# Reordering VectorE, ScalarE and PE in the first two and last four token tiles of the last stage

### What is the reference?

```python
def _moe2_ref(x, w_in, w_out, g_ln):          # x 1536x512, w_in 512x1024, w_out 1024x512
    h = x @ w_in
    h_max = np.max(h, axis=-1, keepdims=True)
    e = np.exp(h - h_max)
    sm = e / (np.sum(e, axis=-1, keepdims=True) + 1e-09)
    solu = h * sm
    mu = np.mean(solu, axis=-1, keepdims=True)
    var = np.mean((solu - mu) ** 2, axis=-1, keepdims=True)
    ln = (solu - mu) / np.sqrt(var + 1e-06) * g_ln
    return (ln @ w_out).astype(np.float32)
```

### Which lines change?

VectorE's work on a tile is cut into pieces (`row_max`, `row_z`, `row_stats`, `row_scaled`). For tiles 0 and 1 the maximum of tile 1 now comes between the statistics of tile 0 and its normalisation, and the `nt_lo` of tile 0 comes ahead of the normalisation of tile 1. The loop of VectorE starts one tile later and the tiles around it are written out. At the end, VectorE makes the `nt_lo` of tile 9 ahead of the softmax of tile 11 and that of tile 10 ahead of the statistics of tile 11; ScalarE rounds tile 9 ahead of the exponentials of tile 11; PE transposes tile 9 ahead of `project` of tile 8, tile 10 ahead of that of tile 9, and tile 11 between the two halves of that of tile 10. No instruction is added or taken away on these engines' data.

```diff
--- before.py
+++ after.py
@@ -776,9 +776,9 @@
             steps(ready, TT // 2 - 2)
             turned_rows_hi(TT - 4, 0)
             exp_row(TT - 2, 0)
+            turned_rows_hi(TT - 3, 1)
             exp_row(TT - 1, 1)
             copy_out(TT - 4, 0, TT // 2 - 2)
-            turned_rows_hi(TT - 3, 1)
             turned_rows_hi(TT - 2, 0)
             copy_out(TT - 3, 1, TT // 2 - 2)
             turned_rows_hi(TT - 1, 1)
@@ -904,9 +904,15 @@
 
 
             def row_softmax(t, r):
+                row_max(t, r)
+                row_z(t, r)
+
+            def row_max(t, r):
 
                 dve.wait_ge(u_full, t + 1)
                 dve.tensor_reduce(t_negmax[:, r:r + 1], bank[:, 2 * r:2 * r + 2, :], AX.XY, ALU.max, negate=True).then_inc(u_max, 1)
+
+            def row_z(t, r):
                 dve.wait_ge(u_exp, t + 1)
                 if not (isinstance(t, int) and (t < 2 or t == TT - 1)):
                     dve.wait_ge(nt_full, t - 1)
@@ -914,6 +920,10 @@
                 dve.tensor_scalar(t_sum_eps[:], t_sum[:, r:r + 1], EPS_SUM, None, ALU.add).then_inc(small_step, 1)
 
             def row_norm(t, r):
+                row_stats(t, r)
+                row_scaled(t, r)
+
+            def row_stats(t, r):
 
                 step0 = SMALL * t
                 z = z_of(t, r)
@@ -928,6 +938,10 @@
                 dve.wait_ge(small_step, step0 + 6)
 
                 dve.tensor_scalar(t_var[:], mean_var[:, 1:2], t_rec2[:, 0:1], EPS_VAR, ALU.mult, ALU.add).then_inc(var_done, 1)
+
+            def row_scaled(t, r):
+                step0 = SMALL * t
+                z = z_of(t, r)
                 dve.wait_ge(rstd_done, t + 1)
                 dve.tensor_tensor(t_scale[:], t_rstd[:], t_rec[:], ALU.mult).then_inc(small_step, 1)
                 dve.wait_ge(small_step, step0 + 7)
@@ -939,22 +953,29 @@
                     dve.tensor_tensor(nt_lo[r][:, c, :], bank[:, turned_bank(t) + c, :], f32(nt_hi[r][:, c, :]),
                                       ALU.subtract).then_inc(nt_lo_done, 1)
 
-            for t in range(2):
-                row_softmax(t, t)
-                row_norm(t, t)
-            with dve.Fori(0, TT // 2 - 2) as j:
-                for r in range(2):
-                    turned_rows_lo(2 * j + r, r)
-                    row_softmax(2 * j + r + 2, r)
-                    row_norm(2 * j + r + 2, r)
-
-            turned_rows_lo(TT - 4, 0)
-            row_softmax(TT - 2, 0)
-            row_norm(TT - 2, 0)
+            row_softmax(0, 0)
+            row_stats(0, 0)
+            row_max(1, 1)
+            row_scaled(0, 0)
+            row_z(1, 1)
+            row_stats(1, 1)
+            turned_rows_lo(0, 0)
+            row_scaled(1, 1)
+            row_softmax(2, 0)
+            row_norm(2, 0)
+            with dve.Fori(0, TT // 2 - 3) as j:
+                for t, r in ((2 * j + 1, 1), (2 * j + 2, 0)):
+                    turned_rows_lo(t, r)
+                    row_softmax(t + 2, r)
+                    row_norm(t + 2, r)
+            for t in (TT - 5, TT - 4):
+                turned_rows_lo(t, t % 2)
+                row_softmax(t + 2, t % 2)
+                row_norm(t + 2, t % 2)
+            turned_rows_lo(TT - 3, 1)
             row_softmax(TT - 1, 1)
-            turned_rows_lo(TT - 3, 1)
+            turned_rows_lo(TT - 2, 0)
             row_norm(TT - 1, 1)
-            turned_rows_lo(TT - 2, 0)
             turned_rows_lo(TT - 1, 1)
 
 
@@ -1111,8 +1132,12 @@
                 mm.then_inc(nt_full, 1)
 
             def project(t, r):
-                pe.wait_ge(o_copied, t + 1)
-                for f in range(FB):
+                project_part(t, r, 0, FB)
+
+            def project_part(t, r, first, end):
+                if first == 0:
+                    pe.wait_ge(o_copied, t + 1)
+                for f in range(first, end):
                     if f % 4 == 0:
                         pe.wait_ge(nt_lo_done, 1 + 2 * t + f // 4 + 1)
                     rows = slice(f % 4 * P, (f % 4 + 1) * P)
@@ -1121,7 +1146,8 @@
                     pe.matmul(bank[:, O0 + r, :], hi, w_h, start=(f == 0), stop=False)
                     pe.matmul(bank[:, O0 + r, :], hi, w_l, start=False, stop=False)
                     mm = pe.matmul(bank[:, O0 + r, :], lo, w_h, start=False, stop=(f == FB - 1))
-                mm.then_inc(o_full, 1)
+                if end == FB:
+                    mm.then_inc(o_full, 1)
 
             pe.wait_ge(x2_split, 2)
             pe.wait_ge(up_split, E_N * FB + FB // 2)
@@ -1142,12 +1168,15 @@
             with pe.Fori(0, TT // 2 - 2) as j:
                 for r in range(2):
                     step(2 * j + r, r)
-            step(TT - 4, 0)
+            turn_rows(TT - 4, 0)
+            hidden(TT - 1, 1)
             turn_rows(TT - 3, 1)
+            project(TT - 4, 0)
             turn_rows(TT - 2, 0)
             project(TT - 3, 1)
+            project_part(TT - 2, 0, 0, FB // 2)
             turn_rows(TT - 1, 1)
-            project(TT - 2, 0)
+            project_part(TT - 2, 0, FB // 2, FB)
             project(TT - 1, 1)
```

### Where does the old version spend its time?

One profiled execution on the slowest core, in us unless ns is written; L12 is line 12 of the kernel. 1 busy time (PEld: TensorE's weight loads), 2 busy tenths in 40 slices (PEclk: granted clock), 3 DMA queues, 4 the chain that ended last, 5 costly groups with the idle time before them and its releaser, 6 DMA issues.

```text
span 906.6 us, 12938 instructions
## 1 busy us (share of the span) xinstructions
PE 887.6 (98%) x4416; PEld 762.9 (84%) x4416; DVE 375.9 (41%) x731; ACT 283.1 (31%) x585; POOL 371.0 (41%) x371
## 2 busy tenths in 40 slices
PE   4999999999999999999999999999999999999998
PEld 3999999999888888888888888888888888788886
DVE  4988898889412121212121211212121213755563
ACT  3888888888311111111010101011111111223222
POOL 4487655663572046602066401167220397411110
PEclk9999999999999999999999999999999999999999
DMA  8666668753340002100012100012100021000001
GB/s 242 170 186 165 186 182 214 196 131 90 91 186 0 0 23 93 70 0 0 0 46 93 46 0 0 0 69 80 36 0 0 0 84 55 12 24 23 12 23 47
DMA packets 25641, 65.22 MB, mean 72 GB/s; under 512 B 5536, under 2 KB 7712, under 8 KB 25480
## 3 DMA queue, kind: packets, MB, share of 16 engines
q1 hardware_dynamic: 23304, 59.12, 22.3%
q10 hardware_dynamic: 2304, 5.70, 2.5%
HBM read 36.80 MB, written 3.31 MB: 44 GB/s over the span
## 4 chain that ended last, share of the span: by engine, by line
PE 95%; DVE 2%; issue 2%; ACT 1%; POOL 1%; SPq 0%; DMA 0%; DVEq 0%; ACTq 0%; POOLq 0%
PE bank L1060 10%; PE bank L1073 10%; PE bank L1062 10%; PE bank L1075 10%; PE bank L1061 10%; PE bank L1074 10%; PE bank L1018 8%; PE bank L995 7%; PE bank L1006 7%; PE bank L1121 2%; PE bank L1123 2%; PE bank L1122 2%; PE bank L979 2%; PE bank L1093 2%; PE bank L1095 2%; PE bank L1094 2%
## 5 line engine op out<-in xcount | busy, mean ns | idle before, releaser
L892 DVE SCALAR_TENSOR_TENSOR g_lo<-bank,g_hi 128x512 fp32r<-128x512 f32 x96 | 66.4, 691 | 344.3 <-ACT g_hi L732 344.3
L732 ACT ACTIVATE g_hi<-bank 128x512 fp32r<-128x512 f32 x96 | 57.4, 598 | 456.9 <-PE bank L1062 456.9
L564 POOL TENSOR_TENSOR y_acc<-y_acc,y_part 128x512 f32<-128x512 f32 x48 | 60.9, 1306 | 270.0 <-DVE y_part L898 270.0
L829 DVE TENSOR_TENSOR pt_lo<-bank,pt_hi 128x384 fp32r<-128x384 f32 x192 | 97.3, 549 | 2.3 <-ACT pt_hi L668 2.3
L822 DVE TENSOR_SCALAR_CACHE_REDUCE masked<-bank 128x768 f32<-128x768 f32 x96 | 91.6, 956 | 15.2 <-PE bank L995 8.8
L659 ACT ACTIVATE prob<-masked,row_min 128x768 f32<-128x768 f32 x96 | 90.1, 939 | 9.4 <-issue 5.4
L668 ACT ACTIVATE pt_hi<-bank 128x384 fp32r<-128x384 f32 x192 | 84.1, 491 | 27.4 <-PE bank L1006 27.4
L1006 PE MATMUL bank<-ident,prob 128*128 128x128 f32 x576 | 79.3, 272 | 1.3 <-DVE pt_lo L829 1.1
L1060 PE MATMUL bank<-x_hi,wa_hi 128*128 x192 | 74.8, 390 | 0.0
L1062 PE MATMUL bank<-x_hi,wa_lo 128*128 x192 | 74.7, 389 | 0.0
L1073 PE MATMUL bank<-g_hi,wa_hi 128*128 128x512 f32 x192 | 74.7, 389 | 0.0
(11 more groups left out here) (137 smaller groups left out, 1675.1 us busy)
## 6 DMA issues: line engine op xcount, KB each, us to landing
w_raw<-weights_in SPq DMA_DIRECT2D x40, 512.0 KB, 3.3
q_hihi<-q_hi SPq DMA_DIRECT2D x30, 192.0 KB, 4.3
k_raw<-k_t SPq DMA_DIRECT2D x8, 384.0 KB, 5.3
v_raw<-v_in SPq DMA_DIRECT2D x8, 384.0 KB, 5.0
k_himask<-k_hi SPq DMA_DIRECT2D x16, 192.0 KB, 4.7
k_hilo<-k_hi SPq DMA_DIRECT2D x16, 192.0 KB, 4.7
k_hilo<-k_lo SPq DMA_DIRECT2D x16, 192.0 KB, 4.9
rec_wide<-rec_rows SPq DMA_DIRECT2D x16, 192.0 KB, 3.3
```

The lines of the kernel that those rows point to most:

```text
L829: dve.tensor_tensor(pt_lo[:, m % PT, :], turned(m), f32(pt_hi[:, m % PT, :]), ALU.subtract).then_inc(pt_lo_done, 1)
```

### What were the times without the change?

| | before |
|---|---|
| time, median of 3 executions | 909.55 us (909.25 to 909.84) |
| profiled execution, its own time | 908.57 us |
| its span in the profile | 906.6 us |
| PE busy | 887.6 us (98%) |
| VectorE (DVE) busy | 375.9 us (41%) |
| ScalarE (ACT) busy | 283.1 us (31%) |
| GpSimd (POOL) busy | 371.0 us (41%) |
| granted TensorE clock, mean | 1.0 of full speed |

### What did the forecast say?

PE was taken to bound the last stage; removing 1.8 us of waits plus three restarts at 0.26 us gives 2.6 us, so 909.55 falls to about 906.9 us, with 906.0 to 908.3 in 8 of 10 cases.

### Did it help?

The kernel needs nearly the same time, 0.28% less.

The changed kernel takes 906.67 us (median of 8 executions, 906.13 to 907.93) against 909.73 us (908.88 to 910.33, 8 executions) before, so the medians are 3.06 us apart. The ratio on record, worked out from the single executions, is 0.9972, with a 95% interval of 0.9963 to 0.9980: faster by 0.28%, about 2.6 us.

A forecast was written before the change was run, and what follows sets the result against it.

The forecast's parts named there:

- The first two waits: First tiles: PE's waits for z of tile 1, holding up `hidden(3)`, and for `nt_lo` of tile 0 both go.
- The third wait: Last tiles: PE's wait for `nt_lo` of tile 9, behind sixteen transposes, goes; it is done 2 us before wanted.
- The two ends are worth their waits independently: Whole last stage, stated for a follow-up run: each PE wait removed is worth its own length, first and last tiles independent.
- The size: PE's last stage: 1.8 us of waits plus three restarts at 0.26 us each, 2.6 us saved.
- Later needs hold: Last tiles: normalised z of tile 11 ready about 1.4 us ahead of its transposes, its `nt_lo` about 1 us ahead of `project`.
- The way to a slower kernel: GpSimd's earlier adds stretch VectorE's normalisations; tile 11's transposes wait 4.6 us, ending at 911.5 us; slower given 0.03.

### Why was the prediction right?

The cause of the gain: PE bounds the last stage, and the change takes away the three waits that PE had in it. The stage, from its first matmul to the start of its last, went from 144.05 to 141.29 us, and the trace after shows no wait of PE there, where 1.8 us in three waits stood before. The time went from 909.73 to 906.67 us, and 906.9 us was forecast.

*The first two waits go because z of tile 1 and `nt_lo` of tile 0 come earlier.* Right, but one move does it. With the new order of the first tiles alone the kernel took 907.82 us against 908.90 us, and the stretch from the transposes of tile 0 to those of tile 1 fell from 13.28 to 11.77 us. With `nt_lo` of tile 0 put back behind the normalisation of tile 1 it was still 11.77 us. So the maximum of tile 1, taken while GpSimd works on the power for tile 0 and ahead of tile 0's normalisation, carries all 1.51 us. The times were forecast closely too: counted from the start of tile 0's transposes, z of tile 1 ended 1.1 us ahead (1.0 reckoned) and `nt_lo` of tile 0 3.0 us behind (3.0 reckoned).

*The third wait goes because `project` of tile 8 now stands between the transposes of tiles 9 and 10.* Right that it goes, but this names only a part of what is needed. The end is here the stretch from the transposes of tile 8 to the start of the last matmul. With PE's order alone it was not shorter but 0.21 us longer than before (31.97 against 31.76 us), with a wait of 1.12 us for `nt_lo` of tile 9, since VectorE still did the softmax of tile 11 first. With VectorE's and ScalarE's order alone it was 36.40 us. With all three it was 30.61 us, 1.15 us less than before. With `project` of tile 10 left whole it was 31.48 us: VectorE's new order makes tile 11's z 0.67 us too late for transposes right behind `project` of tile 9, and the split covers that.

*The two ends are worth their waits independently.* Shown: 1.51 us at the beginning and 1.15 us at the end, each the same alone and together.

*The size: 1.8 us of waits plus 0.26 us for each of three restarts, 2.6 us.* The two stretches gave 2.66 us, but the terms were rougher, and that they add up so well is in part luck. The two early waits were listed with 0.39 and 0.46 us and were worth 1.51 us (0.33 us more for each), the late one with 0.98 us and was worth 1.15 us (0.17 us more). For the late one two things stand behind that number. From the start of the transposes of tile 9 to `project` of tile 9 PE took 2.90 us before; the two groups of transposes now take 0.80 and 0.79 us, which saves 1.31 us. But the new order lets `project` of tile 8 start behind transposes, which makes it 0.13 us longer, and 0.03 us go to the split of `project` of tile 10 and to rounding. The prediction put that at nothing, since "the change moves work and takes none away". It also took the long first matmul for the price of a wait: behind transposes it lasts 0.47 to 0.48 us in the trace after without a wait, so two of the three long first matmuls are still there, and only that of `project` of tile 0 is gone (0.50 us before, 0.39 after).

*Later needs hold.* They did. The normalised z of tile 11 was 1.96 us ahead of its transposes (1.4 us was reckoned), `nt_lo` of tile 9 2.06 us ahead of its `project` (2 us was reckoned), and both halves of `nt_lo` of tile 11 were 0.65 us ahead of theirs (1 us was reckoned).

*The way to a slower kernel: GpSimd's adds, now earlier, stretch VectorE's normalisations, and tile 11's transposes wait 4.6 us.* The stretching was there, but not new: the normalisation of tile 1 took 1.74 us before and after, against 0.81 and 0.82 us for tile 0. No wait of PE came of it, as VectorE had slack. The scale of a tile, a product of two columns, takes 0.16 us with GpSimd idle; for tile 1, beside GpSimd's adds, it took 1.24 us before and 1.08 us after (timeline of after; the first row holds the first two of the four adds):

```profile
777.56 2.54 POOL L564 TENSOR_TENSOR y_acc<-y_acc,y_part 128x512 f32<-128x512 f32 x2
...
779.04 1.08 DVE L946 TENSOR_TENSOR t_scale<-t_rstd,t_rec 128x1 f32<-128x1 f32 x1
...
889.24 0.16 DVE L946 TENSOR_TENSOR t_scale<-t_rstd,t_rec 128x1 f32<-128x1 f32 x1 [0.66 <-POOL t_rstd L627]
```

`nt_lo`, whose one operand lies in PSUM, kept its 1.29 us beside the same adds. The Trainium skill, "SBUF — State Buffer", section "SBUF: two separate sides", calls the ports that VectorE and GpSimd share an exclusive lock: a VectorE instruction with two SBUF inputs and a GpSimd instruction that reads SBUF cannot hold it together, and the one that starts first has it for its whole length. The trace agrees for the scale, which has two SBUF inputs: it starts at 779.04 us, inside the second add, and ends at 780.12 us, as that add ends (780.10 us). No run here separates what stretches the normalisation itself.

### What carries over to other kernels?

Where one engine bounds a stage, list its waits there and ask of each which engine does something less urgent first. Here a wait cost its listed length and 0.20 to 0.33 us more (0.20 for the wait of 0.67 us with `project` of tile 10 left whole), and where the new order lets a block of matmuls start behind transposes that did not before, it gave 0.13 us back. Look at all engines of the chain when an order is changed: here PE's new order alone lost 0.2 us at the end, the other two engines' alone lost 4.6 us (1.7 of it at a lower clock), and all three gained 1.15 us. Where the new order made another input late, half of an independent block of work put in front covered it.

### What was not expected of the hardware?

A wait of PE can cost more than its length. After a wait of 3.16 us, in the one execution with only VectorE and ScalarE reordered at the end, the granted clock fell to 0.50, the lower of the two levels (1.2 GHz): matmuls started 0.43 us apart instead of 0.227 us until 898 us, and by 900 us the clock was back at 1.00. From the transposes of tile 11 to the last matmul it took 13.21 us instead of 11.54 us. Behind waits of 0.67 to 1.12 us in the other kernels the clock stayed at 1.00. The Trainium skill, "TensorE: Matmul & The Clock Gate", section "What's actually happening", says that the throttled level is the default and activity releases it; the fall behind the idle time and the rise under matmuls in this execution agree with that.
